# Loading q and k with two neighbouring rows to a partition, and turning each block with two products

### What does this kernel compute?

```python
def _attn_ref(q, k, v, n_global, n_local):      # q, k, v: (2, 8, 768, 64)
    scores = scale * np.matmul(q, k.transpose(0, 1, 3, 2))
    ...
    scores = scores + bias[None, :, :, :]
    scores = np.where(keep, scores, -1000000000.0)   # global columns, or the last n_local rows
    scores = scores - np.max(scores, axis=-1, keepdims=True)
    a = np.exp(scores)
    a = a / (np.sum(a, axis=-1, keepdims=True) + 1e-09)
    return np.matmul(a, v)
...
    attn_out = _attn_ref(**attn_kwargs)
    x = np.ascontiguousarray(attn_out.transpose(0, 2, 1, 3)).reshape(B * S, H * D)
    x = _moe_ref(x=x, **moe_kwargs)              # soft mixture, 8 experts
    return _moe2_ref(x=x, **moe2_kwargs)         # the two best of 8 experts
```

### Which lines change?

Two neighbouring rows of a head go to one partition, so a piece is 512 bytes instead of 256, and one transfer brings both heads of q, or of k (two transfers a pair instead of four). In the tile a head's rows are now split by parity: entry `(h, 2j+i)` of partition `p` is row `256j + 2p + i` of head `h`. Turning a block therefore takes, for each of the heads, a product of its 128x64 entries with the identity, written to that head's 64 partitions and to every second column, so that the turned rows are in order. Everything behind the PSUM bank is as before.

```diff
-    QK_DMAS, V_DMAS = 16 * 4, 16
+    QK_DMAS, V_DMAS = 16 * 2, 16
...
-        raw_qk = [[view(QB, P) for _ in range(2)] for _ in range(2)]
+        raw_qk = [[view(2, QB, HD) for _ in range(2)] for _ in range(2)]
...
             def load_qk(p):
                 b, hp = divmod(p, PAIRS)
                 for n, t in enumerate((q, k)):
-                    for h in range(2):
-                        sp.dma_start(raw_qk[p % 2][n][:, :, h * HD:(h + 1) * HD],
-                                     t[b, 2 * hp + h].rearrange("(i p) d -> p i d", p=P)).then_inc(qk_loaded[p % 2], 16)
+
+                    sp.dma_start(raw_qk[p % 2][n].rearrange("p h (j i) d -> p (h j) (i d)", i=2),
+                                 t[b, 2 * hp:2 * hp + 2].rearrange("h (j p i) d -> p (h j) (i d)", p=P, i=2)
+                                 ).then_inc(qk_loaded[p % 2], 16)
...
                 for c, (t, i) in enumerate(blocks):
-                    last = transpose(o[:, c * P:(c + 1) * P], raw_qk[s][t][:, i, :])
+
+                    pair = o[:, c // 2 * 2 * P:(c // 2 + 1) * 2 * P].rearrange("p (n i) -> p i n", i=2)
+                    for h in range(2):
+                        last = mm(pair[h * HD:(h + 1) * HD, c % 2, :], raw_qk[s][t][:, h, i, :], ident[:], start=True, stop=True)
                 last.then_inc(qk_transposed, 1)
```

### Where does the old version spend its time?

One profiled execution on the slowest core, in us unless ns is written; L12 is line 12 of the kernel. 1 busy time (PEld: TensorE's weight loads), 2 busy tenths in 40 slices (PEclk: granted clock), 3 DMA queues, 4 the chain that ended last, 5 costly groups with the idle time before them and its releaser, 6 DMA issues.

```text
span 381.0 us, 8650 instructions
## 1 busy us (share of the span) xinstructions
PE 349.9 (92%) x2918; PEld 250.2 (66%) x2918; DVE 183.9 (48%) x592; ACT 169.0 (44%) x436; POOL 215.0 (56%) x422
## 2 busy tenths in 40 slices
PE   6698999999888998889999999999999999999980
PEld 5466677777654443455777777777777767777760
DVE  2788888888562200484462725326227217262210
ACT  2577688887341110162453636236226326362320
POOL 4776777777601050016167777576768765757741
PEclk9999999999999999899999999999999999999995
DMA  9999899999999999992779788697868784423432
GB/s 170 226 259 320 233 263 296 261 306 349 363 402 393 397 397 394 397 384 80 219 220 249 198 228 226 192 249 173 243 161 247 174 248 144 62 30 42 49 51 34
DMA packets 71993, 88.87 MB, mean 233 GB/s; under 512 B 41632, under 2 KB 42128, under 8 KB 71952
## 3 DMA queue, kind: packets, MB, share of 16 engines
q1 hardware_dynamic: 66464, 79.84, 64.4%
q0 software_dynamic: 5200, 8.49, 16.0%
q10 hardware_dynamic: 288, 0.00, 0.0%
HBM read 77.33 MB, written 10.99 MB: 232 GB/s over the span
## 4 chain that ended last, share of the span: by engine, by line
PE 73%; DMA 7%; ACT 7%; issue 6%; DVE 3%; POOL 2%; DVEq 1%; ACTq 0%
PE y_bank L1655 26%; PE y_bank L1658 13%; DMA weight_ring<-in_moe_w 6%; ACT arena L809 5%; PE h_banks L1644 5%; PE y_bank L1306 4%; PE h_banks L1512 4%; PE h_banks L1394 4%; PE bank L1580 3%; PE y_bank L1549 3%; PE h_banks L1306 3%; PE bank L1306 3%; POOL arena L634 2%; PE bank L1426 2%; PE bank L1429 2%
## 5 line engine op out<-in xcount | busy, mean ns | idle before, releaser
L1655 PE MATMUL y_bank<-w_hi,hT_hi 128*128 128x512 f32 x224 | 90.8, 405 | 0.8 <-ACT hT_hi L894 0.8
L1257 DVE SCALAR_TENSOR_TENSOR hT_lo<-h_banks,hT_hi 128x512 fp32r<-128x512 f32 x56 | 38.5, 690 | 109.6 <-ACT hT_hi L894 109.2
L1655 PE MATMUL y_bank<-w_lo,hT_hi 128*128 128x512 f32 x224 | 87.7, 392 | 0.0
L894 ACT ACTIVATE hT_hi<-h_banks 128x512 fp32r<-128x512 f32 x56 | 33.3, 598 | 104.9 <-PE y_bank L1658 52.4
L570 POOL TENSOR_TENSOR turn_mark<-turn_mark 128x1 f32<-128x1 f32 x135 | 43.8, 327 | 38.5 <-DMA out_rows<-arena,add_row 13.1
L634 POOL TENSOR_TENSOR arena<-arena,row_inv 128x512 f32<-128x512 f32 (+1 forms) x48 | 48.9, 1041 | 23.4 <-DVE row_inv L1074 23.4
L1658 PE MATMUL y_bank<-w_hi,hT_lo 128*128 128x512 f32 x224 | 60.1, 390 | 0.0
L809 ACT ACTIVATE arena<-arena,neg_max 128x256 f32<-128x256 f32 (+1 forms) x96 | 45.9, 479 | 20.2 <-DVE neg_max L1061 20.2
L731 POOL DMA_INDIRECT out_rows<-arena,add_row x28 | 45.3, 1616 | 14.3 <-issue 13.7
L1655 PEld LDWEIGHTS y_bank<-w_hi,hT_hi 128*128 128x128 f32 x224 | 43.6, 195 | 11.4 <-issue 3.5
L1658 PEld LDWEIGHTS y_bank<-w_hi,hT_lo 128*128 128x128 f32 x224 | 42.0, 188 | 9.2
(11 more groups left out here) (202 smaller groups left out, 510.2 us busy)
## 6 DMA issues: line engine op xcount, KB each, us to landing
weight_ring<-in_moe_w SPq DMA_DIRECT2D x15, 2048.0 KB, 12.8
weight_ring<-in_moe_w SPq DMA_DIRECT2D x24, 1024.0 KB, 5.6
arena<-in_moe_w SPq DMA_DIRECT2D x5, 2048.0 KB, 12.9
arena<-in_q SPq DMA_DIRECT2D x16, 192.0 KB, 4.5
arena<-in_k SPq DMA_DIRECT2D x16, 192.0 KB, 5.2
arena<-in_v SPq DMA_DIRECT2D x8, 384.0 KB, 4.8
out_rows<-zero_row SPq DMA_DIRECT2D x2, 1536.0 KB, 10.9
out_rows<-arena,add_row POOLq DMA_INDIRECT x28, 4.9
```

The lines of the kernel that those rows point to most:

```text
L894: nc.scalar.activation(hidden_of(hT_hi, half), h_banks[half][:, :, 0:FR], ACT.Relu).then_inc(h_hi_stored[half], 1)
L1257: vec.scalar_tensor_tensor(hidden_of(hT_lo, half), h_banks[half][:, :, 0:FR], 0.0, hidden_of(hT_hi, half), ALU.max, ALU.subtract).then_inc ...
L1655: mm(y_of(i), hT_hi[:, n, :], w[e % 2][:, n, :], start=(n == 0 and w is w_hi), stop=False)
```

### How long did it take before?

| What | Value |
| --- | --- |
| Median of 3 runs | 382.09 us (381.75 to 382.22) |
| The profiled execution, its own time | 382.79 us |
| Span of its trace | 381.0 us |
| Granted TensorE clock, mean | 0.985 |
| PE (TensorE) busy | 349.9 us (92%) |
| POOL (GpSimd) busy | 215.0 us (56%) |
| DVE (VectorE) busy | 183.9 us (48%) |
| ACT (ScalarE) busy | 169.0 us (44%) |
| DMA packets | 71993, of which 41632 under 512 B |

### What did the forecast say?

TensorE was taken to bound attention between about 49 and 89 us, and the weights' transfers the kernel behind it. 382.1 + 7 for slower turns - 2 for cheaper loads = 387; predicted 387.0 us, range 382.8 to 390.5.

### What happened to the run time?

The kernel now needs 4.2% more time.

The changed kernel takes 398.28 us (median of 4 runs, 396.54 to 401.17) against 382.15 us before: slower, ratio 1.0417 (95% interval 1.0381 to 1.0452), some 16 us. The forecast was 387.0 us. The profiled execution of the changed kernel is the longest of its four, 401.17 us.

What follows compares the result with a forecast made beforehand.

Steps and rivals of the forecast that it cites:

- 7 us forecast at the end of attention: Attention stage: slower turns on TensorE make the stage some 7 us longer.
- forecast 1 to 3: Attention before 49 us: nine turns lie only partly on the chain of waits and cost an estimated 1 to 3 us.
- forecast 5.3: Attention behind 49 us: the 12 or so turns there pay the whole increase, 5.3 us.
- the forecast step: Attention, one turn of four blocks on TensorE: goes from 0.44 to 0.88 us.
- the 2 us that the load was to give back: Transfers of q and k: twice the piece shortens them, and 2 us of the loss come back.
- The backlog of 3 us: Transfers behind the first six units, issued only when heads are done: backlog at that gate about 3 us, 2 taken back.
- The rival that the prediction named: Up to 168 us transfers are the true limit; shorter q and k loads outweigh TensorE's loss: about 379 us; faster 0.11.

### Why was the prediction wrong?

The forecast was a loss of about 5 us: the products would lengthen attention by some 7 us, and cheaper transfers would give 2 us back. The measured loss is 16.1 us (398.28 against 382.15). It has three parts, each measured with that part alone in the kernel, beside a kernel before of 382.89 us. Ratios have 95% intervals of 0.8, 0.6 and 0.3 points either way. The end of attention (89.94 us before) is read from one profiled execution of each kernel.

| What was in the kernel | Time | Loss | Attention ends | Later by |
| --- | --- | --- | --- | --- |
| the products alone, in the path that runs | 389.39 us | 6.5 us | 97.08 us | 7.14 us |
| the products only in the path that is jumped over | 387.17 us | 4.3 us | 94.66 us | 4.72 us |
| the load alone, old transposes | 385.2 us | 2.3 us | 92.57 us | 2.63 us |
| all of the change | 398.28 us | 16.1 us | 104.90 us | 14.96 us |

At the end of attention the three add up to 14.49 us of the 14.96. In the time they add up to 13.1 us of 16.1, within the intervals taken together. Two of them cost only in the first 45 us: from the turn that began at 44.75 us in the kernel before to the end of attention, the changed kernel lost 5.65 us and the one with the products alone 5.64 us; the other two lost 0.01 us each.

The time lies 11.3 us above the forecast of 387.0 us, and two steps of the prediction failed. It took 2 us off for the load, which costs 2.3 us: 4.3 us of the miss. It put a longer path to jump over at nothing, and that costs 4.3 us alone.

**Main cause: two products in place of one transpose, in the path that runs.** It is the largest part, 6.5 us of the 16.1. It was forecast, and the size of the whole was right: 7 us forecast at the end of attention, 7.14 us measured with the products alone, of which 1.50 us arose ahead of the turn that began at 44.75 us before (forecast 1 to 3) and 5.64 us from there on (forecast 5.3). The size of one turn was not right: it was put at 0.88 us, four times the 0.22 us of four records, and takes 1.02 us. The chain of the kernel before had said so, just ahead of the rows that the prediction read: a set of sixteen records of the heads' products, of the same shape, took 0.37 + 0.22 + 0.22 + 0.22 = 1.03 us, since the first four take longer.

```profile
71.23 0.37 PE bank L1426 x4
71.60 0.22 PE bank L1429 x4
```

By luck the error did little harm. Twelve turns in a row came every 3.50 us before (44.75 to 83.27 us, 11 steps) and come every 3.94 us in the changed kernel (54.06 to 97.38 us): 0.44 us more, the forecast step, while a turn grew by 0.58 us. The rest falls into waits that were there before: the transposes of probabilities ahead of a turn took 1.27, 1.15 or 0.81 us on the chain before, and take 1.03, 1.02 or 0.81 us after. Writing to every second column of PSUM costs nothing that shows: with contiguous columns a turn also took 1.02 us. The Trainium skill, TensorEngine Tiling (Array Packing), section "Gotcha 2: Feature Incompatibilities", says that column tiling excludes the transpose mode for float32 data. That would be why the new layout, whose heads do not lie side by side, needs full products; no run here shows it.

**What the prediction left out: a longer program to jump over.** The kernel holds a general path for other counts, ahead of the one that runs, and its turns grew too. The prediction counted only turns that are executed. With products put only into the path that never runs, TensorE still started its first turn at 12.32 us instead of 7.29, 6.74 us after the counts landed instead of 2.14, and the kernel took 387.17 us. With the whole change but the skipped path short, the delay behind the counts was 1.88 us, and the kernel took 392.41 us instead of 398.28. So 144 skipped instructions cost about 4 to 6 us. What TensorE waits for in that time has no name in the profile. The trace has transfers of instructions, without the engine that they are for: in the two kernels with the long delay TensorE started 1.5 us after a 16 KB one had ended (12.32 after 10.82 us, 13.90 after 12.44 us), and in the others such a transfer began only after the first turn had. That points to a fetch of instructions and does not show it. The Trainium skill, Runtime: NRT & Kernel Launch, section "Instruction fetch mechanics", says that a taken branch to a target outside the sequencer's present window forces a fetch of the target before execution goes on. The delay fits that; how far such a window reaches is not shown by these runs.

**What failed outright: the 2 us that the load was to give back.** The load alone made the kernel 2.3 us slower. With it the two small counts landed at 6.7 to 7.7 us in each of four kernels, and at 5.2 to 5.6 us in the three with the old load; every engine's branch waits for them, and TensorE's first turn moved from 7.29 to 9.50 us. Later the cheaper transfers met nobody who waited for them: in the kernel before TensorE waited for k twice, 3.0 us in all and the last time until 11.95 us, and behind that no engine waited for q, k or v. The waits of the queue that issues the transfers, in the first 120 us, show where the saved time went, before and after (L462 and L463 load v and wait for the heads, L457 loads q and k and waits for their turns: us in all, times, longest):

```profile
SPq L457 <- PE h_banks L1306: 15.6, 5, 4.8
...
SPq L462 <- PE bank L1429: 9.6, 5, 6.2
```

```profile
SPq L463 <- PE bank L1433: 34.8, 6, 9.3
SPq L457 <- PE h_banks L1330: 21.8, 5, 4.8
```

The transfers were busy nearly all the time before, and still they did not set the pace: next to TensorE they were a second, almost equally busy unit. Made cheaper, they wait for TensorE. The backlog of 3 us that the prediction read into a full queue could not be cashed in, because the next loads are issued only when TensorE has finished heads.

**The rival that the prediction named**, that the transfers were the true limit and the time would end near 379 us, fell with the load alone: with TensorE's work unchanged it would have had to be faster, and was not.

**What stays open:** why the counts land later with the new load. Holding back the second pair's transfers until they had landed moved them only from 7.67 to 6.74 us, and the time not at all (393.45 against 392.41 us). Nor was it a full set of transfer engines: from 3 to 4 us, before the counts had landed, their busy share was 0.31 to 0.36 in the four kernels with the new load and 0.77 to 0.99 in the three with the old.

Behind attention some of the loss is the clock. In the profiled execution the first product of the routed layer's hidden part starts 17.57 us later (196.62 against 179.05 us), 2.6 us more than attention's end. Of these, 1.9 us arise in the last stretch before that product: the same pieces of work took 8.98 us before and 10.92 us after. Its windows (length, TensorE busy and so on, granted clock, DMA share, GB/s) and one of its pieces, before and after:

```profile
170.07:179.05 8.98, 8.48 (x87) 5.87 (x87) 5.38 (x19) 1.58 (x3) 4.79 (x5) 1.00 0.21 64
172.13 0.90 PE h_banks L1589 x2
```

```profile
185.70:196.60 10.90, 10.41 (x86) 6.66 (x87) 5.71 (x19) 1.24 (x3) 5.87 (x7) 0.84 0.26 84
188.02 1.75 PE h_banks L1593 x2
```

The granted clock was 1.00 there before, and 0.84 after. Ahead of this stretch the chain before holds a transfer of weights until 168 us; after, it holds small pieces of VectorE until 185.70 us, the routing. With the products alone the stretch took 8.98 us, as before. Why the clock fell there in some kernels and not in others is not shown.

### What carries over to other kernels?

A layout that makes transfers cheaper is worth its price only where somebody waits for the transfers: look for waits of the working engines on them, not for a busy queue. Count the price in whole sets of the new form, ends included, not in the spacing inside a set. And count instructions that are never executed as well: a path that is jumped over ahead of the first work can delay it by microseconds.

### What did the runs show of the hardware?

- Skipped code has a price. With 144 more instructions in a path that does not run, TensorE's first work behind the branch came 6.74 us after the two counts that the branch reads had landed, instead of 2.14 us, and the transposes behind the longer idle (5.67 us instead of 1.37) ran slower: eight transposes took 1.91 us instead of 1.04 us, the granted clock over the first 20 us being 0.83 instead of 1.00. Idle of TensorE is thus paid twice.
- Twice the piece does not give twice the rate. From 7 to 8 us, where almost only pieces of one size move, the rate was 214, 221 and 221 GB/s in the three kernels with q and k in 256-byte pieces, and 289, 337 and 340 GB/s in three of the four with 512-byte pieces (the fourth holds transfers back then); the weights reach about 400 GB/s later.
- A product that goes to 64 partitions and to every second float32 column of PSUM takes as long as one that writes neighbouring columns: 1.02 us for a turn of 16 records either way.
